# Local attention in strips of 32 queries with 128 keys each, two query tiles of two heads per step

## The diff under test

A strip of 32 queries now has its own 128 keys: its three neighbouring blocks of 32 and the global block. The scores are taken strip by strip (32-column weights, 128 keys), the result of a tile is 128 x 128 instead of 128 x 256, and one step unit covers two query tiles of two heads, started every second step. The transposes follow three steps behind the scores and the value products five (in the old count four and six would be twice the old lags). The value products need one block of 128 rows per strip, so the value input holds 16 strip blocks and 4 blocks for the global queries, 20 instead of 8. The key rows hold 27 blocks of 32 instead of 23. The global scores are taken in pieces of 256 and 32 columns instead of 320. The up products start at step 24 instead of 23, the weights are loaded and split at later steps, and other events move by one to four steps.

```diff
-KW = 23 * SG
+KW = 27 * SG
 QZ = KW + SL
 HEADW = QZ + SG
 GH = 4
 NHEADS = BATCH * HEADS
 NGROUPS = NHEADS // GH
-PAIRS = 2 * NHEADS
+STRIPS = SL // SG
+VC = STRIPS + SL // P
...
-U0 = 23
+U0 = 24
...
-    if s % 8 == 1 and 0 <= (s - 9) // 8 < NGROUPS:
-        found.append(("G0", (s - 9) // 8))
-    if s % 8 == 2 and 0 <= (s - 10) // 8 < NGROUPS:
-        found.append(("G1", (s - 10) // 8))
+    if s % 8 == 3 and 0 <= (s - 11) // 8 < NGROUPS:
+        found.append(("G0", (s - 11) // 8))
+    if s % 8 == 5 and 0 <= (s - 13) // 8 < NGROUPS:
+        found.append(("G1", (s - 13) // 8))
...
+def at(s, lag):
+
+    return (s - lag) // 2 if (s - lag) % 2 == 0 and 0 <= (s - lag) // 2 < NHEADS else None
+
+
 def global_values_in(s):
-    return (s - 11) // 8 if s % 8 == 3 and 0 <= (s - 11) // 8 < NGROUPS else None
+    return (s - 15) // 8 if s % 8 == 7 and 0 <= (s - 15) // 8 < NGROUPS else None
 
 
 def burst_in(s):
-    return s // 8 - 1 if s % 8 == 0 and 0 <= s // 8 - 1 < NGROUPS else None
+    return s // 8 - 1 if s % 8 == 1 and 0 <= s // 8 - 1 < NGROUPS else None
+
+
+def late(s):
+
+    return s % 8 == 2 and s // 8 - 1 >= 2
...
-def score_bank(s):
-
-    return int(s < U0 and s % 2 == 1 and s not in (9, 17))
-
-
-def score_before(s):
-    return max([j for j in range(s) if score_bank(j) == score_bank(s)], default=-1)
-
-
-LAST_Y_SCORE = max(s for s in range(PAIRS) if score_bank(s) == 1)
+def score_bank(g):
+
+    return int(2 * g < U0 and g % 2 == 1 and g not in (5, 9))
...
-W_STEP = ([5, 7, 9, 13, 15, 17, 21, 23] + [70 + 2 * j for j in range(8)]
+W_STEP = ([12, 14, 16, 18, 20, 22, 24, 26] + [72 + 2 * j for j in range(8)]
           + [U0 + N1 + 4 + 2 * j for j in range(8)])
...
-        maskb = sb(ctx, "maskb", [P, 3, 256], bf16)
+        maskb = sb(ctx, "maskb", [P, 3, P], bf16)
...
-        vv = [sb(a, f"vv{r}", [P, 2, 8 * DV]) for r in range(SLOTS)]
+        vv = [sb(a, f"vv{r}", [P, 2, VC * DV]) for r in range(SLOTS)]
...
-                return 4 * p - 6 if p < SLOTS else 8 * ((p - SLOTS) // 2) + 12
+                return 4 * p - 6 if p < SLOTS else 8 * ((p - SLOTS) // 2) + 16
...
-                return 1 + j if j < 3 else W_STEP[W_BEFORE[j]] + 2
+                return 7 + j if j < 3 else W_STEP[W_BEFORE[j]] + 2
...
-                    if 4 * p - 8 == s:
+                    if 4 * p - (8 if p < SLOTS else 7) == s:
...
-            def scores(s):
-                p, t = divmod(s, QT)
-                if t == 0:
+            def scores(g):
+                p = g // 2
+                if g % 2 == 0:
                     pe.wait_ge(kq_in[p % SLOTS], kq_loads(p))
-                if score_before(s) >= 0:
-                    pe.wait_ge(bias_ok, 2 * (score_before(s) + 1))
-                if s % 8 == 0 and s // 8 - 1 >= 2:
-                    pe.wait_ge(gexp_ok, s // 8)
-                if s in (11, 19):
-                    pe.wait_ge(gexp_ok, s // 8)
-
-                for j in range(2):
-                    k, q, _ = of_head(2 * p + j)
-                    last = mm(s_bank(s, j), q[:, P * t:P * (t + 1)], k[:, 160 * t:160 * t + 256], True, True)
+                if score_before(g) >= 0:
+                    pe.wait_ge(bias_ok, 4 * (score_before(g) + 1))
+                if g % 4 == 1 and g // 4 - 1 >= 2:
+                    pe.wait_ge(gexp_ok, g // 4)
+                if g in (7, 11):
+                    pe.wait_ge(gexp_ok, g // 4)
+
+                for u in range(2):
+                    t = 2 * (g % 2) + u
+                    for w in range(4):
+                        first = 96 * ((4 * t + w) // 2) + 64 * (w % 2)
+                        for j in range(2):
+                            k, q, _ = of_head(2 * p + j)
+                            last = mm(s_bank(g, j)[32 * w:32 * (w + 1), P * u:P * (u + 1)],
+                                      q[:, P * t + 32 * w:P * t + 32 * (w + 1)], k[:, first:first + P], True, True)
                 last.then_inc(s_ok, 1)
 
             def global_scores(G):
-                pe.wait_ge(bias_ok, 16 * (G + 1))
+                pe.wait_ge(bias_ok, 4 * min(4 * G + (4 if G < 2 else 5), NHEADS))
 
                 for i in range(2):
                     for hh in range(GH):
                         k, _, qg = of_head(GH * G + hh)
                         c = (i + hh) % 2
-                        last = mm(g_ps(G)[SG * hh:SG * (hh + 1), c, 0:320], qg, k[:, 64 + 320 * c:384 + 320 * c],
-                                  True, True)
+                        local = k[:, 64 + 384 * c:448 + 384 * c].rearrange("p (i n) -> p i n", n=96)[:, :, 0:64]
+                        mm(g_ps(G)[SG * hh:SG * (hh + 1), c, 0:256].rearrange("p (i n) -> p i n", n=64), qg, local,
+                           True, True)
+                for i in range(2):
+                    for hh in range(GH):
+                        k, _, qg = of_head(GH * G + hh)
+                        last = mm(g_ps(G)[SG * hh:SG * (hh + 1), (i + hh) % 2, 256:288], qg, k[:, 32:64], True, True)
                 last.then_inc(gs_ok, 1)
...
-            def transposes(gp):
-                pe.wait_ge(exp_ok, gp + 1)
-                transposed(("T", gp), [e_sb[gp % 2][:, P * c:P * (c + 1)] for c in range(4)])
+            def transposes(g):
+                pe.wait_ge(exp_ok, g + 1)
+                transposed(("T", g), [e_sb[g % 2][:, P * c:P * (c + 1)] for c in range(4)])
...
-            def values(gp):
-                p, t = divmod(gp, QT)
-                k = o_head(gp // 2)
-                bank, slot = o_ps[o_bank(k)], P_IDX[("T", gp)] % PSLOTS
-                read_from_bank(("T", gp))
-                if t % 2 == 0 and o_before(k) >= 0:
+            def values(g):
+                p = g // 2
+                k = o_head(g)
+                bank, slot = o_ps[o_bank(k)], P_IDX[("T", g)] % PSLOTS
+                read_from_bank(("T", g))
+                if o_before(k) >= 0:
                     pe.wait_ge(o_ok, o_before(k) + 1)
-                if t == 0:
+                if g % 2 == 0:
                     pe.wait_ge(v_in[p % SLOTS], 16 * (p // SLOTS + 1))
 
-                for j in range(2):
-                    at = DV * (2 * (t % 2) + j)
-                    for c, vc in ((0, t), (1, QT + t)):
-                        for w in range(4):
-                            rows, col = slice(32 * w, 32 * (w + 1)), P * (2 * j + c) + 32 * w
-                            last = mm(bank[rows, at:at + DV], probs[slot][:, col:col + 32],
-                                      vv[p % SLOTS][:, j, DV * vc:DV * (vc + 1)], c == 0, c == 1)
+                for i in range(4):
+                    u, j = divmod(i, 2)
+                    for w in range(4):
+                        strip = 4 * (2 * (g % 2) + u) + w
+                        last = mm(bank[32 * w:32 * (w + 1), DV * i:DV * (i + 1)],
+                                  probs[slot][:, P * i + 32 * w:P * i + 32 * (w + 1)],
+                                  vv[p % SLOTS][:, j, DV * strip:DV * (strip + 1)], True, True)
                 last.then_inc(pv_ok, 1)
...
-                if s == 2:
+                if s == 3:
                     pe.wait_ge(ident_in, 16)
                 G = burst_in(s)
-                late = G is not None and G >= 2
-                if s < PAIRS and not late:
-                    scores(s)
-                if s in (1, 2):
+                if at(s, 0) is not None and not late(s):
+                    scores(at(s, 0))
+                if s in (2, 4):
                     warm(3)
                 if G is not None:
                     global_scores(G)
-                if 0 <= s - 2 < PAIRS:
-                    transposes(s - 2)
+                if at(s, 3) is not None:
+                    transposes(at(s, 3))
                 if global_values_in(s) is not None:
                     global_values(global_values_in(s))
                 if 0 <= s - U0 < N1 + N2:
@@ -714,10 +734,10 @@
                     up_c(s - C0)
                 for use in extras(s):
                     extra_transposes(use)
-                if s < PAIRS and late:
-                    scores(s)
-                if 0 <= s - 3 < PAIRS:
-                    values(s - 3)
+                if at(s, 0) is not None and late(s):
+                    scores(at(s, 0))
+                if at(s, 5) is not None:
+                    values(at(s, 5))
...
-            def row_max(s):
-                dve.wait_ge(s_ok, s + 1)
-                if s >= 2:
-                    dve.wait_ge(exp_ok, s - 1)
-                for j in range(2):
-                    v.tensor_tensor_reduce(m_sb[s % 2][:, 256 * j:256 * (j + 1)], s_bank(s, j),
-                                           maskb[:, (s % QT + 1) // 2, :],
+            def row_max(g):
+                dve.wait_ge(s_ok, g + 1)
+                if g >= 2:
+                    dve.wait_ge(exp_ok, g - 1)
+                for i in range(4):
+                    u, j = divmod(i, 2)
+                    t = 2 * (g % 2) + u
```

(132 more changed lines are left out.)

## The program it belongs to

```python
batch, n_heads, seq_l, seq_g, head_dim = (4, 8, 512, 32, 64)
...
k_all = np.concatenate([k_g, k_l], axis=2)
v_all = np.concatenate([v_g, v_l], axis=2)
out_g = np.matmul(sm(scale * np.matmul(q_g, k_all.transpose(0, 1, 3, 2))), v_all)
s_ll = scale * np.matmul(q_l, k_l.transpose(0, 1, 3, 2))
mask = np.abs(pos[:, None] - pos[None, :]) <= window          # window = 32
s_ll = np.where(mask, s_ll, -1000000000.0)
s_lg = scale * np.matmul(q_l, k_g.transpose(0, 1, 3, 2))
out_l = np.matmul(sm(np.concatenate([s_lg, s_ll], axis=-1)), v_all)
x = rows of concatenate([out_g, out_l])                       # 4 x 544 x 512
...
xn = (x - mu) / np.sqrt(var + 1e-06) * g_ln                   # first MLP, 512 -> 2048 -> 512
x = x + np.maximum(xn @ w_ch1, 0.0) @ w_ch2
...
h = np.maximum(x @ w_in, 0.0)                                 # second MLP, 512 -> 1024 -> 512
out = h * sigmoid(conv3(h)) @ w_out
```

## Baseline

| what | value |
|---|---|
| time, median of 3 runs | 761.3 us (760.42 to 762.63) |
| span of the profiled execution | 760.7 us |
| TensorE busy | 746.1 us, 98% of the span |
| VectorE / ScalarE / GpSimd busy | 336.3 / 295.1 / 139.3 us |
| chain that ended last | PE 94%, ACT 2%, DVE 1%, DMA 1%, issue 1% |
| moved by DMA | 88.03 MB, 116 GB/s over the span |

### Its profile

One profiled execution on the slowest core, in us unless ns is written; L12 is line 12 of the kernel. 1 busy time (PEld: TensorE's weight loads), 2 busy tenths in 40 slices (PEclk: granted clock), 3 DMA queues, 4 the chain that ended last, 5 costly groups with the idle time before them and its releaser, 6 DMA issues.

```text
span 760.7 us, 16627 instructions
## 1 busy us (share of the span) xinstructions
PE 746.1 (98%) x6802; PEld 638.4 (84%) x6802; DVE 336.3 (44%) x901; ACT 295.1 (39%) x758; POOL 139.3 (18%) x114
## 2 busy tenths in 40 slices
PE   8989999999999999999999999999989999999998
PEld 4656777777777778998989998888889999999997
DVE  4766434443354424422122222113167776677764
ACT  6977354453545442432122221111133433433343
POOL 0342000000000000432032430110202232223222
PEclk9999999999999999999999999999999999999999
DMA  9575414242253002362623683522533212221200
GB/s 329 177 275 167 149 49 161 60 121 92 65 177 112 4 29 98 113 193 73 205 68 107 187 262 114 168 82 63 160 116 114 74 46 89 62 88 34 86 31 30
DMA packets 84428, 88.03 MB, mean 116 GB/s; under 512 B 8832, under 2 KB 66432, under 8 KB 84352
## 3 DMA queue, kind: packets, MB, share of 16 engines
q1 hardware_dynamic: 83984, 86.37, 35.4%
q10 hardware_dynamic: 368, 0.59, 0.3%
HBM read 57.33 MB, written 29.62 MB: 114 GB/s over the span
## 4 chain that ended last, share of the span: by engine, by line
PE 94%; ACT 2%; DVE 1%; DMA 1%; issue 1%; POOL 0%; ACTq 0%; DVEq 0%
PE u_ps L513 38%; PE y_ps L513 27%; PE s_ps L513 17%; PE t_ps L554 6%; PE o_ps L513 5%; DMA identf<-in_ident 1%; PE u_ps L554 1%; ACT e_sb L926 1%; ACT probs L952 0%; ACT w_hi L986 0%; ACT e_sb L929 0%; POOL hb L1093 0%; ACT xn L968 0%; ACT y_sb L1033 0%; DVE xn L752 0%
## 5 line engine op out<-in xcount | busy, mean ns | idle before, releaser
L841 DVE SCALAR_TENSOR_TENSOR hb<-u_ps,hb 128x384 fp32r<-128x384 f32 (+1 forms) x48 | 28.9, 602 | 175.9 <-ACT hb L996 175.9
L513 PE MATMUL u_ps<-xc,w_hi 128*128 128x274 f32 x512 | 100.2, 290 | 0.0
L996 ACT ACTIVATE hb<-u_ps 128x384 fp32r<-128x384 f32 (+1 forms) x48 | 25.3, 527 | 175.4 <-PE u_ps L513 175.4
L858 DVE SCALAR_TENSOR_TENSOR conv_h<-relu_h,conv_sb,conv_h 128x272 f32<-128x272 f32 x128 | 88.7, 693 | 4.6
L513 PE MATMUL u_ps<-xn,w_hi 128*128 128x256 f32 x448 | 86.6, 291 | 0.1
L1093 POOL TENSOR_TENSOR hb<-gated,hb 128x272 fp32r<-128x272 f32 x64 | 54.9, 858 | 156.4 <-ACT hb L1026 156.4
L513 PEld LDWEIGHTS u_ps<-xc,w_hi 128*128 128x128 f32 x512 | 81.5, 190 | 0.2
L952 ACT COPY probs<-t_ps 128x512 f32<-128x512 f32 (+1 forms) x67 | 36.5, 546 | 103.5 <-PE t_ps L554 103.3
L1078 POOL TENSOR_TENSOR w_lo<-w_raw,w_hi 128x1024 fp32r<-128x1024 f32 x22 | 52.6, 2390 | 127.9 <-ACT w_hi L986 127.9
L513 PE MATMUL u_ps<-xc,w_lo 128*128 128x274 f32 x256 | 74.5, 291 | 0.0
L1012 ACT ACTIVATE relu_h<-u_ps 128x274 f32<-128x274 f32 x64 | 25.7, 401 | 122.0 <-PE u_ps L513 122.0
(11 more groups left out here) (109 smaller groups left out, 1505.8 us busy)
## 6 DMA issues: line engine op xcount, KB each, us to landing
w_raw<-in_wall SPq DMA_DIRECT2D x22, 512.0 KB, 3.8
two<-in_kq SPq DMA_DIRECT2D x15, 640.0 KB, 5.9
xc<-y_parts SPq DMA_DIRECT2D x8, 1092.0 KB, 5.8
vv<-in_vx SPq DMA_DIRECT2D x16, 520.0 KB, 6.5
y_parts<-yT SPq DMA_DIRECT2D x16, 512.0 KB, 3.5
xn_parts<-xn SPq DMA_DIRECT2D x14, 512.0 KB, 3.4
xb<-xn_parts SPq DMA_DIRECT2D x14, 512.0 KB, 6.6
y_first<-y_sb SPq DMA_DIRECT2D x17, 256.0 KB, 4.8
```

Source lines behind the costliest of these rows:

```text
L513: return nc.tensor.matmul(out, lhsT, rhs, start=start, stop=stop)
L841: v.scalar_tensor_tensor(out=lo, in0=u_ps[n % 2][:, 0:width], scalar=0.0, in1=hi.bitcast(f32), op0=ALU.max, op1=ALU.subtract).then_inc(hlo ...
L858: v.scalar_tensor_tensor(out=cv, in0=h[:, n:CN + n], scalar=conv_sb[:, f, n:n + 1], in1=cv, op0=ALU.mult, op1=ALU.add).then_inc(cv_ok, 1)
L996: nc.scalar.activation(h_parts(n)[0], u_ps[n % 2][:, 0:width], ACT.Relu).then_inc(hhi_ok, 1)
```

## Timing with the edit

Change in run time: -5.9%.

The changed kernel took 717.19 us (median of 4, 716.03 to 718.14) against 761.92 us before (median of 4): ratio 0.9409, 95% interval 0.9389 to 0.9429, 44.7 us less. The forecast was 715 us.

What follows compares the result with a forecast made beforehand. TensorE was taken as full in the shared stretch, with ScalarE's floor and transfers limiting the first stretch. 761 - 32 (shared stretch) - 14 (first stretch) = 715 us, range 703 to 729.

Steps and rivals of the forecast that it cites:

- time taken off TensorE comes off the end: Attention sharing the core with the first up and down products: TensorE has no idle time to speak of.
- The price of the small score products: New unit's scores, 32 instructions of 128 columns: at most 1.00 us by columns, about 0.6 if row halves overlap.
- the lower bound: Scores of a new unit: about 0.6 us, if the row halves overlap as well.
- The strongest case for no gain: Score products don't overlap, 2.5 us a unit, and larger value loads delay the start: 765 us; slower had chance 0.03.
- The gain per unit: Two query tiles of two heads: 1.8 to 2.2 us instead of 3.62, so 1.4 to 1.8 less.
- the old 0.59 us: One set of transposes in a new unit, priced as in the old kernel at about 0.59 us.
- The gain of the first stretch: First 12 units, before the up products: 14 us counted, down from 17 because of larger value transfers.
- ScalarE's floor: First 12 units: four exponentials of 0.40 and one copy of 0.55, 2.15 us a unit, would give 17 us.
- the transfers (48 us): Before the up products start some 17 MB must come in, at 350 GB/s 48 us.
- the main term: About 20 of 32 units in the full, shared stretch: 28 to 36 us less, say 32.

## Review

### Why the prediction was right in its total, and where two of its terms were off

The time fell from 761.9 to 717.2 us, within the forecast range of 703 to 729 and 2.2 us above the 715 forecast. **The main cause is TensorE's own work where the attention shares the core with the first MLP.** Take the stretch from the first up product of the first MLP to the first product of the second MLP. TensorE is busy there for 490.2 of 490.5 us before and 449.7 of 450.4 us after, and 40.1 of the 44.8 us that the traces gained up to its end were gained in it. With the score, transpose and value instructions of the changed kernel issued twice in that stretch, and nothing else changed, 28.7 us of it came back (747.5 us). Time for ScalarE's halved exponentials was not the cause: TensorE waited 1.0 us for ScalarE in that stretch of the kernel before. The shorter ScalarE work is needed to keep the gain, though: with each exponential of the shared stretch computed twice the changed kernel took 724.5 us.

Point by point:

- *What bounds it.* The forecast held that time taken off TensorE comes off the end in the shared stretch. It did: 2.02 us less in each of 20 units (a unit is two query tiles of two heads), and 40 us less in the stretch.
- *The price of the small score products.* The forecast had 0.6 to 1.0 us for 32 instructions of 128 columns with 32-column weights, from 16 of 320 columns in 1.25 us. They took 0.60 us: the lower bound, at which the forecast had the two halves of the rows overlap as well as the four column groups. The strongest case for no gain, that they don't overlap (2.5 us), is refuted by that row. The Trainium skill, TensorEngine Tiling (Array Packing), section Available Configurations, counts 64 x 32 as 8 independent tiles; the row agrees.
- *The gain per unit was put too small* (1.4 to 1.8 us forecast, 32 us counted in the stretch; 2.02 and 40.1 measured). The term that was mis-sized is the time of scores, transposes and value products in a new unit: 1.8 to 2.2 us forecast, 0.60 + 0.44 + 0.59 = 1.63 us measured. At the lower bound for the scores the forecast's own sum gives 1.8 us a unit, 36 us; it counted the middle, and that is about half of the missing 8 us. Most of the rest is in the transposes, for which it kept the old 0.59 us. They take 0.59 us behind scores and 0.44 us behind an up or down product, and the new order puts most of them behind a down product. The run with the doubled instructions gives the same prices from the other side. A second copy right behind the first cost 0.48 us for the scores, 0.43 for the transposes and 0.45 for the value products, against 0.60, 0.44 and 0.59. An up product took 1.62 us behind scores or value products and 1.43 otherwise, a down product 1.59 and 1.39. So a price of 0.12 to 0.20 us stands wherever the shape in which the products use the array changes (128 x 128 for transposes, up and down products, other shapes for scores and value products), and none where only the kind changes: two old steps have eight such changes, a new unit four. The 11.4 us of the 40.1 that the doubling didn't bring back go with them. No run changed the number of these changes alone, so that this last part is read from the traces and not tested. The Trainium skill, TensorEngine Tiling (Array Packing), section Key Properties, says that a change of tiling mode drains the engine. The 0.12 to 0.20 us at a change of shape agree with such a drain, and no run tells it from the load of the first weights.
- *The gain of the first stretch was put too high* (14 us forecast, 4.7 measured). This is the stretch up to the first up product, which holds attention alone. The forecast took ScalarE's floor (2.15 us a unit) and the transfers (48 us) as limits of their own, and left VectorE out. Its 14 us don't follow from its terms either, since 64 less 48 is 16. The transfers did fill the DMA engines, at 411 GB/s from 8 to 31 us and at 363 from 36 us, and the first up product waited until 59 us; by then 20.0 MB had been moved, where the forecast had 17. From 30 to 59 us VectorE was busy for 25.3 us, 6.8 of them because its instructions ran beside GpSimd's splitting of the weights: a multiplication of 0.69 us took 2.59. With value loads of the old size the kernel gained 2.5 us (near the noise), without VectorE's multiplication of the first weight blocks 4.8, with both 8.0, and the first up product came 1.8, 3.6 and 9.9 us sooner. With both it starts at 49.1 us, near the 47 that ScalarE's floor alone would have given by the forecast (17 us off 64). So both transfers and VectorE held it up. In the times their shares add up; only at the start of the first up product, in one execution each, do they bring more together than alone. The weights put back to their old steps left the time as it was (717.2 us): VectorE then waited 5.3 us for weights still in transfer.
- *Too little in one term (8 us), too much in the other (9 us).* The total is as close as it is by luck, because these two cancelled. The sign and the mechanism of the main term were right, two sizes were not.

Open: TensorE also stood in single waits of 0.4 to 2.9 us that the profile puts down to "issue", in the middle of a series of small score or value products. They were there with value loads of the old size too (2.0 and 2.1 us), and aren't in the trace before. They come behind the same instructions of the program in several runs, behind the 26th of a series of 32 score products (between 19 and 22 us) and the 27th of a later one (between 30 and 34 us), also with the old size of the value loads and without VectorE's multiplication. That speaks for something in the program's instruction stream rather than in the data; what it is wasn't found.

### What to carry to other kernels

Where an engine is full, the gain of work taken off it is its instruction time plus the changes of shape between phases that disappear: read from the chain of waits what a phase costs behind each kind of predecessor, and price the new order by that. Where several engines are nearly full, take the work of every one of them through the stretch, not only of the one relieved: moved work can meet an engine that shares something with it. And when a forecast is right in sum, compare it by stretch: here one term was 8 us too small, another 9 us too large.

### What the runs showed of the hardware

- Some VectorE instructions that only use SBUF waited for a GpSimd elementwise instruction that ran beside them: a TENSOR_TENSOR of two SBUF inputs took 2.59 and 2.06 us instead of 0.69, and of the TENSOR_SCALAR ones two of 1.00 us in sum became 3.04, and one of 0.17 became 1.61. Not all did: four BATCH_NORM_STATS2 of 1.40 us in all (at 48.34 us with the weights put back to their old steps) and a RECIPROCAL of 0.18 us (at 42.14 us), from SBUF to SBUF too, kept their length beside such an instruction. Those that read PSUM also kept theirs: the row maxima stayed at 0.28 to 0.29 us throughout. It goes the other way as well: where VectorE's multiplication had started first, at 41.17 us, GpSimd's instruction of 41.59 us took 2.50 us instead of 2.38, and with the weights put back, behind a multiplication started at 27.98 us, one took 2.67. The Trainium skill, GPSIMD Engine Reference, section Specifications, has it that GpSimd shares its SBUF interfaces with VectorE, with contention for instructions of two SBUF inputs or in a two-port mode; the TENSOR_TENSOR rows agree, and no run shows the mode of the TENSOR_SCALAR ones. The traces add the price: the rest of GpSimd's 2.4 us instruction.
- 32 fp32 products of 64 x 32 weights and 128 columns pass in 0.48 us when TensorE is already at them, 0.60 us behind products of another shape.
- Behind waits of TensorE of 3.9 us (before 49.2 us) and 3.0 us (before 55.3 us) its granted clock was 0.67 in the mean from 50 to 60 us, and 0.50 from 57 to 61 us, which is the level of 1.2 GHz. The first up product took 2.86 us there instead of 1.44, so that the shared stretch began with 1.4 us lost.
- Twice the exponentials in 20 units, none of them on the fullest engine, cost 7.3 us: ScalarE had been busy for 134.7 of 450 us between the first up products of the two MLPs, and was still on the chain from scores to transposes.
